# TensorE transposes the identity into a spare PSUM bank before the first q and between the first k and the first scores

### Which function is being tuned?

```python
scores = scale * np.matmul(q, k.transpose(0, 1, 3, 2))
scores = np.where(block_i >= block_j, scores, -1000000000.0)
attn = np.exp(scores - max); attn = attn / (sum + 1e-09)
x = (attn @ v) as [2304, 512]
h = (1 / (1 + exp(-(x @ w_gate)))) * (x @ w_val) @ w_out      # 512 -> 1536 -> 512
out = sum over e of p[:, e:e+1] * (np.maximum(h @ w1[e], 0) @ w2[e])   # 512 -> 1024 -> 512
```

### What does the change do?

TensorE makes 18 transposes of the 128x128 identity into bank 1 of `pt` before q's first transposes, and 14 more between k's first transposes and the first scores. Nothing reads what they write: the bank is overwritten by the first transposes of probabilities that use it. No semaphore is added.

```diff
                 mm.then_inc(prep_ps, 1)

+            def warm_up(count):
+
+                for x in range(count):
+                    nc.tensor.transpose(pt[:, 1, P * (x % 4):P * (x % 4) + P], ident[:, :], ident[:, :])
+
+            warm_up(18)
             prep(0)
             prep(1)
+            warm_up(14)
             for n in range(PAIRS + 2):
                 beat = BEATS * n
                 scores(n, 0)
```

### What did one profiled run look like?

How to read it: one execution, slowest core, us unless ns; L and a number is a source line. 1 busy time by engine, 2 the same in 40 slices (tenths; PEclk the granted TensorE clock), 3 DMA queues, 4 the chain that set the end, 5 groups by cost and what they waited for, 6 DMA issues and landing times.

```text
span 1380.4 us, 21390 instructions
## 1 busy us (share of the span) xinstructions
PE 1355.2 (98%) x7736; PEld 1254.4 (91%) x7736; DVE 860.8 (62%) x1375; ACT 705.6 (51%) x1378; POOL 423.0 (31%) x582
## 2 busy tenths in 40 slices
PE   7999999999999999999999999999999999999999
PEld 5888879999989898999999898989899999989897
DVE  5999985774647363867755554737677546455362
ACT  5999995653524252646634442425466435344241
POOL 3787874541122021215410221202144202122100
PEclk9999999999999999999999999999999999999999
DMA  4548631222153131322231542212222213121302
GB/s 100 140 132 182 171 88 65 77 87 82 56 132 96 55 90 33 108 77 76 84 99 30 125 106 77 69 54 91 79 77 83 87 31 108 45 80 59 92 9 84
DMA packets 190217, 117.84 MB, mean 85 GB/s; under 512 B 63872, under 2 KB 168352, under 8 KB 190112
## 3 DMA queue, kind: packets, MB, share of 16 engines
q1 hardware_dynamic: 187120, 111.41, 28.4%
q0 software_dynamic: 1792, 4.76, 2.1%
q10 hardware_dynamic: 1200, 0.30, 0.1%
HBM read 102.27 MB, written 14.16 MB: 84 GB/s over the span
## 4 chain that ended last, share of the span: by engine, by line
PE 95%; DVE 2%; ACT 1%; issue 1%; POOL 0%; DMA 0%; SPq 0%; ACTq 0%; DVEq 0%; POOLq 0%
PE pb L1068 28%; PE pb L1069 28%; PE pb L1070 28%; PE pt L479 3%; PE ov L505 3%; PE st L450 3%; PE ov L502 1%; DVE pzl L382 1%; PE st L465 1%; PE ov L521 1%; ACT pzh L302 1%; DVE xcl L682 0%; ACT probs L286 0%; DVE nmax L364 0%; DMA qn<-in_q_dram 0%
## 5 line engine op out<-in xcount | busy, mean ns | idle before, releaser
L1068 PE MATMUL pb<-xch,ul 128*128 128x384 f32 x1176 | 395.2, 336 | 4.5 <-DVE xcl L682 2.3
L1070 PE MATMUL pb<-xch,uh 128*128 128x384 f32 x1176 | 393.3, 334 | 0.0
L1069 PE MATMUL pb<-xcl,uh 128*128 128x384 f32 x1176 | 393.0, 334 | 0.0
L844 POOL TENSOR_TENSOR us<-ura 128x256 f32<-128x256 f32 x84 | 65.8, 783 | 838.0 <-DVE ul L777 822.2
L1068 PEld LDWEIGHTS pb<-xch,ul 128*128 128x128 f32 x1176 | 220.8, 188 | 9.9 <-issue 4.5
L1070 PE MATMUL pb<-ch,rh 128*128 128x512 f32 x576 | 224.6, 390 | 0.0
L1069 PE MATMUL pb<-cl,rh 128*128 128x512 f32 x576 | 224.5, 390 | 0.0
L1068 PE MATMUL pb<-ch,rl 128*128 128x512 f32 x576 | 224.0, 389 | 0.0
L1069 PEld LDWEIGHTS pb<-xcl,uh 128*128 128x128 f32 x1176 | 220.8, 188 | 0.9
L1070 PEld LDWEIGHTS pb<-xch,uh 128*128 128x128 f32 x1176 | 220.7, 188 | 0.0
L956 DVE TENSOR_TENSOR cl<-craw,ch 128x512 fp32r<-128x512 f32 x132 | 94.0, 724 | 107.8 <-ACT ch L891 107.4
(11 more groups left out here) (126 smaller groups left out, 2296.6 us busy)
## 6 DMA issues: line engine op xcount, KB each, us to landing
ura<-in_moe_w_dram SPq DMA_DIRECT2D x96, 256.0 KB, 3.1
craw<-in_moe_w_dram SPq DMA_DIRECT2D x96, 256.0 KB, 2.8
ura<-in_moe_w_gate_dram SPq DMA_DIRECT2D x36, 256.0 KB, 3.2
x1d<-halves SPq DMA_DIRECT2D x32, 288.0 KB, 2.7
ura<-in_moe_w_val_dram SPq DMA_DIRECT2D x36, 256.0 KB, 3.2
craw<-in_moe_w_out_dram SPq DMA_DIRECT2D x36, 256.0 KB, 2.9
out_dram<-mixed SPq DMA_DIRECT2D x18, 256.0 KB, 2.1
qn<-in_q_dram SPq DMA_DIRECT2D x32, 128.0 KB, 2.6
```

The source lines that it names most:

```text
L844: nc.gpsimd.tensor_tensor(us[:, 0, :], a21, a22, ALU.add).then_inc(us_ok, 1)
L1068: nc.tensor.matmul(acc, lhs[1], rhs[0], start=start, stop=False, skip_group_check=True)
L1069: nc.tensor.matmul(acc, lhs[0], rhs[1], start=False, stop=False, skip_group_check=True)
L1070: return nc.tensor.matmul(acc, lhs[0], rhs[0], start=False, stop=stop, skip_group_check=True)
```

### What were the times without the change?

| | |
|---|---|
| median of 3 runs | 1380.47 us (1380.29 to 1382.31) |
| the profiled execution | 1382.2 us, span 1380.4 us |
| TensorE busy | 1355.2 us, 98% of the span |
| VectorE, ScalarE, GpSimd busy | 62%, 51%, 31% |
| granted TensorE clock, mean | 0.999 |

### What did the forecast say?

TensorE, with 95% of the chain, was taken as the bound. An earlier clock rise would save 3.3 us, about half lost, leaving about 1.9 us: 1378.6 us against 1380.5, range 1376.3 to 1381.2.

### What happened to the run time?

The kernel needs nearly the same time, 0.16% less.

The changed kernel takes 1378.91 us (median of 20 executions, 1378.71 to 1379.74); the kernel before takes 1380.85 us in the same comparison (median of 20, 1380.29 to 1382.86). The medians are 1.94 us apart. The ratio of the two kernels' times is 0.9984 with a 95% interval of 0.9978 to 0.9991: a gain beyond the noise and, by its middle, within 0.2% (the medians by themselves give 0.9986).

The account below looks back on a forecast made before the run.

Parts of the forecast that it names:

- The time saved at the start reaches the end, since TensorE holds 95% of the chain: Whole program: TensorE holds 95% of the chain that ended last, so time saved on it at the start should reach the end.
- The 18 fit before q's arrival, the 14 before ktl: Start: 18 end at about 5.95 us, at most 0.1 us lost; 14 need about 1.55 us at the later rate, which fits.
- The clock is what decides: First stretch: five transposes take 1.30 us at 5.98 and 0.71 us at 25.93, so it runs at 1.2 GHz.
- The rate comes up near 8.3 us, so q's and k's first transposes stay slow: Start: unbroken work brings 2.4 GHz at about 8.3 us instead of about 18.4; early q and k transposes probably stay slow.
- Of the 3.3 us that the rate could save between 9.9 and 18.4 us, about half goes to waits and a later fall: From 9.9 to 18.4 us: 7.4 us busy, 3.3 us savable; about half lost to exponentials, loads and a likely clock fall.
- The kernel before, at 1380.5 us, has its rate up at 18.4 us: Kernel before: 2.4 GHz comes at about 18.4 us, and its time of 1380.5 us is the base of the forecast.
- The total of 1.9 us: Whole kernel: about 1.9 us saved, or 1378.6 us against 1380.5.
- the halving: From 9.9 to 18.4 us: about half of the 3.3 us should be lost, written as about 1.9 us saved.
- The strongest way to the other side, 1381.9 us, with a clock still low at 8.3 us: Before the scores: clock still low at 8.3 us, the 14 delay the scores by 1.4 us, nothing regained; no separate chance given.

### Why was the prediction right, and which of its steps were off?

The main cause: the added transposes bring TensorE's clock to its higher level before its first real work instead of near 18 us, and keep it there across the idle stretch between k and the scores. In the profiles of the changed kernel and of the kernel before, q's first five transposes take 0.71 instead of 1.30 us, and the first transposes of probabilities start at 15.51 instead of 18.90 us. By medians of 20 executions each the gain is 1.94 us (1378.91 against 1380.85 us; 1378.6 was predicted, and a saving of 1.9 us).

- *The time saved at the start reaches the end, since TensorE holds 95% of the chain.* Right in the main. The lead of 3.39 us at the first transposes of probabilities is 3.1 us at the last copy of an attention output (226.4 against 229.5 us) and 3.3 us at the end of the span. With 14 further transposes ahead of the scores these started 1.61 us later and the span was 1.8 us longer.
- *The 18 fit before q's arrival, the 14 before ktl.* Right: 18 from 2.08 us, q's transposes at 5.87 us (5.98 before), and 0.24 us left before the scores.
- *The clock is what decides.* Right. With six transposes ahead of q instead of 18, and none behind k, the rate was as before and so was the time: 1380.94 us, a ratio of 0.9999 (0.9989 to 1.0008). The page TensorE: Matmul & The Clock Gate of the Trainium skill, Part 4, says that the full rate does not engage for transposes in TensorE's transpose mode. Here 18 transposes with nothing else ahead of them raised it: the next five took 0.71 instead of 1.30 us, and the 14 behind them 0.12 us each where the 18 had taken 0.21. The trace names all of them matmuls and does not show whether that mode was on.
- *The rate comes up near 8.3 us, so q's and k's first transposes stay slow.* Wrong. It was up by 5.87 us in the changed kernel's profile, and inside q's transposes when 28 followed k instead of 14. The prediction put the rise more than 2 us too late. What it left out is worth 0.99 us: the scores start at 8.89 instead of 9.88 us, since q and k are transposed and split earlier.
- *Of the 3.3 us that the rate could save between 9.9 and 18.4 us, about half goes to waits and a later fall.* Right in size for this pair of kernels. From the first scores to the first transposes of probabilities the time went from 9.02 to 6.62 us: 2.40 us saved, 0.9 less than the 3.3, while TensorE's waits there grew from 0.48 to 1.70 us. The later fall came too, near 19.5 us. From the second pair's scores to the first copy of an attention output the changed kernel took 12.6 us, and the kernel before, in a profile where its clock stayed up, took 11.9: a price of 0.7 us. (With the 18 alone the clock stayed up there as well, and it took 11.9 us too.) Together this is 1.6 us, about half of 3.3. But half of 3.3 is 1.65 us, and the prediction wrote 1.9 as what is left.
- *The kernel before, at 1380.5 us, has its rate up at 18.4 us.* This was taken for granted, and it was off. Three profiles of this kernel were taken, of executions of 1382.2, 1383.05 and 1381.17 us. The 18.4 us stem from the first, which is 1.35 us above the later median of 1380.85 us. The third had the rate up by 17.6 us, 0.4 us less between first scores and first transposes of probabilities (8.60 against 9.02), and no fall behind it, where the first had the clock at 0.50 from 22 to 24 us and lost 0.6 us. By mean clock most executions are like the third: of 38 executions of the kernel before, 27 had a mean clock of 1.0 and took 1380.34 to 1381.27 us, and 11 had 0.999 and took 1381.29 us or more. Against the third profile the changed kernel leads by 2.96 us at the first transposes of probabilities, and by 2.3 us at the end. No profile shows where the remaining 0.4 us down to 1.94 went.
- *The total of 1.9 us.* It was nearer than its steps, and that is luck. It left out a gain of 0.99 us for q and k. On the other side it had about 0.2 us too much from the halving, and left out 0.4 us for the earlier rise in the kernel before and 0.4 us that no profile shows. The two sides, about 1 us each, cancelled.
- *Both parts are needed.* The prediction did not split them. With the 18 alone the median was 1380.38 us: TensorE idled for 1.77 us before the scores, and the granted clock was 0.50 from 10 to 16 us. With the 14 alone it was 1380.32 us: the clock rose under the 14, but they held the scores up to 10.52 us. Each alone has a ratio whose interval includes 1 (0.9983 to 1.0002, and 0.9986 to 1.0004), so a gain of one part by itself is not shown.
- *The strongest way to the other side, 1381.9 us, with a clock still low at 8.3 us.* It did not come in any of the 20 executions (1378.71 to 1379.74 us). With the 14 alone the clock was still low at 8.3 us and the scores were held up to 10.52 us, and yet the median was 1380.32 us, since the rate rose under them and their time was regained behind.

What stays open: in the changed kernel the five executions with a mean clock of 1.0 took 1378.74 to 1379.12 us (median 1378.90) and the fifteen with 0.999 took 1378.71 to 1379.74 us (median 1378.93), though the fall cost 0.7 us in the profile. That an execution without the fall pays for it by a later first rise is a guess; no profile of one was taken. Filling the idle stretch at 16.3 to 17.8 us as well was not tried.

### What carries over to other kernels?

Where a kernel's first matmuls take about twice as long as the same ones later (here 1.30 against 0.71 us for five), and TensorE has nothing to do while the first loads come in, fill that stretch up to the arrival with harmless work, and fill the next idle stretch too, or the rate can be lost again (with the 18 alone it was, by time and mean clock, in seven of ten executions). Size each fill by the rate that holds there (18 in 3.8 us at the lower, 14 in 1.7 us at the higher), since what spills over is paid at the end: with 28 instead of 14 the scores started 1.6 us later and the span was 1.8 us longer. And judge a gain of 0.1% by many executions, not by a pair of profiles: here the first pair said 3.3 us, another profile of the kernel before 2.3 us, and the medians 1.94 us.

### What did the runs show of the hardware?

- The granted clock in the rows shows 1.00 while the rate is still the lower one: in the kernel before it was 1.00 from 6 to 18 us, with q's five transposes at 1.30 us. Up to the first rise only the durations tell the rate; from then on the column does, in all eight profiles.
- The moments at which the clock rises and falls differ between executions of the same kernel: of three executions of the kernel before, one had the higher rate by 17.6 us and was not at 0.50 at all after 20 us, one rose near 18.4 us and was at 0.50 from 22 to 25 us, and one was at 0.50 from 22 to 28 us, with spans of 1379.4, 1380.4 and 1381.2 us. The same page of the Trainium skill, Part 1, says that the chip's look at TensorE's activity runs freely and is not set by the kernel's start, so that the moment of the change varies. These profiles agree that it varies.
- With the 18 transposes ahead of q alone, the idle stretch of 1.77 us ahead of the scores lost the rate in the profiled execution. By time and mean clock seven of the ten executions are of that kind (1380.0 to 1382.3 us, 0.995 to 0.998) and three kept it (1378.6 to 1378.9 us, 0.999): by these signs one and the same gap has both outcomes. Behind the idle 1.47 us before the second pair's scores, too, the clock fell within 2 us in the changed kernel and stayed at 1.00 in the third profile of the kernel before.
